# Six lower parts of x move from VectorE to GpSimd in the first forward stage of a Fourier mixer with a feed-forward layer

### What does this kernel compute?

```python
# x: (4, 3008, 256), w_in: (256, 2048), w_out: (2048, 256), all float32
X = np.fft.rfft(x, axis=1)
Yr = X.real @ w_r - X.imag @ w_i + b_r
Yi = X.real @ w_i + X.imag @ w_r + b_i
Yr = np.sign(Yr) * np.maximum(np.abs(Yr) - 0.01, 0.0)   # the same for Yi
y = np.fft.irfft(Yr + 1j * Yi, n=3008, axis=1).reshape(12032, 256)
h = y @ w_in
out = (np.maximum(h, 0.0) + alpha * np.minimum(h, 0.0)) @ w_out
```

### What was edited?

Of the 16 units of the first forward stage, the six in `X_POOL` get their lower part from GpSimd instead of VectorE. The lower parts of the 16 units are counted by two semaphores, one for each engine, and `x_low_wait` waits on the right one. The table of the last pairs (`last_raw`, in the tile `rows`) is still cleared by GpSimd, now between units 7 and 11; its six small loads are issued by SP behind the loads of the mixing weights, instead of by GpSimd.

```diff
+X_POOL = (3, 5, 7, 11, 13, 15)
...
+        def x_low_wait(eng, s):
+
+            if s >= S_HEAD:
+                eng.wait_ge(x_lo_done, s - S_HEAD + 1)
+            elif s in X_POOL:
+                eng.wait_ge(x_low_pool, X_POOL.index(s) + 1)
+            else:
+                eng.wait_ge(x_low_dve, sum(u not in X_POOL for u in range(s + 1)))
...
             def load_head_x(s):
                 if s >= 10:
-                    sp.wait_ge(x_lo_done, s - 9)
+                    x_low_wait(sp, s - 10)
...
             for s in range(S_HEAD):
                 load_head_x(s)
             load_table(0)
...
+            sp.wait_ge(last_zero, 1)
+            for b in range(2 * HEAD_V):
+                load_last(b)
             for p in range(4):
                 load_pair(p)
...
                 product(s_bank(s), [(dft_hi[:, :], hi)], last=False)
                 if s < S_HEAD:
-                    pe.wait_ge(x_lo_done, s + 1)
+                    x_low_wait(pe, s)
                 product(s_bank(s), [(dft_hi[:, :], lo)], first=False, last=False)
...
             for s in range(S_HEAD):
-                split_x(s, True)
+                split_x(s, s not in X_POOL)
...
             def rest_x(s):
                 pool.wait_ge(x_hi_done, s + 1)
-                rest(x_lo[0:NA, s % 2, :], x_place(s), x_hi[0:NA, s % 2, :]).then_inc(x_lo_done, 1)
+                rest(x_lo[0:NA, s % 2, :], x_place(s), x_hi[0:NA, s % 2, :]
+                     ).then_inc(x_low_pool if s < S_HEAD else x_lo_done, 1)
...
-            pool.wait_ge(x_lo_done, 8)
-            pool.memset(last_raw, 0.0).then_inc(last_zero, 1)
-            pool.wait_ge(last_zero, 1)
-            for b in range(2 * HEAD_V):
-                load_last(b)
+            pool.wait_ge(x_zero, 2)
+            for s in X_POOL:
+                if s == 11:
+                    x_low_wait(pool, 6)
+                    x_low_wait(pool, 7)
+                    pool.memset(last_raw, 0.0).then_inc(last_zero, 1)
+                rest_x(s)
             rest_tw(0)
```

More of the change, by code:

```diff
@@ L247, in mixer_kernel @@
         x_zero, back_zero = sem("x_zero"), sem("back_zero")
+        x_low_dve, x_low_pool = sem("x_low_dve"), sem("x_low_pool")
         back_part_done, lo_zero = sem("back_part_done"), sem("lo_zero")
@@ L404, in load_x @@
                     return
-                sp.wait_ge(x_lo_done, max(s - X_RING + 1, S_HEAD))
+                if s - X_RING >= S_HEAD:
+                    x_low_wait(sp, s - X_RING)
+                else:
+                    x_low_wait(sp, S_HEAD - 2)
+                    x_low_wait(sp, S_HEAD - 1)
                 g, b = divmod(2 * s, NB)
@@ L488, in load_ffw, with load_last @@
                              wout_v[:, 2 * w:2 * w + 2, :]).then_inc(ffw_loaded[w % 2], 16)
+            def load_last(b):
+                row = HEAD_V * 2 * DIM
+                sp.dma_start(bass.AP(rows[:, :, :].tensor, b * row + b * NA, [[32 * row, 4], [2 * HEAD_V * NA, PAIRS_END], [1, NA]]),
+                               idft[HEAD_ROWS:HEAD_ROWS + 4 * PAIRS_END, 0:NA].rearrange("(e r) a -> r e a", e=PAIRS_END)
+                               ).then_inc(last_loaded, 16)
             for s in range(S_HEAD):
@@ L1151, in rest_x @@
                 dve.wait_ge(x_hi_done, s + 1)
-                rest(x_lo[0:NA, s % 2, :], x_place(s), x_hi[0:NA, s % 2, :]).then_inc(x_lo_done, 1)
+                rest(x_lo[0:NA, s % 2, :], x_place(s), x_hi[0:NA, s % 2, :]
+                     ).then_inc(x_low_dve if s < S_HEAD else x_lo_done, 1)
             def rest_pair(p):
@@ L1473, in rest_wout @@
                      wout_hi[:, w, :, :].rearrange("p m e -> p (m e)")).then_inc(wout_lo_done, 1)
[L1475 to L1480, removed]
             pool.memset(idft_parts[ROWS:P, 1, :].bitcast(F32), 0.0).then_inc(lo_zero, 1)
```

### Where does the old version spend its time?

One profiled execution on the slowest core, in us unless ns is written; L12 is line 12 of the kernel. 1 busy time (PEld: TensorE's weight loads), 2 busy tenths in 40 slices (PEclk: granted clock), 3 DMA queues, 4 the chain that ended last, 5 costly groups with the idle time before them and its releaser, 6 DMA issues.

```text
span 1366.6 us, 21935 instructions
## 1 busy us (share of the span) xinstructions
PE 1358.5 (99%) x7030; PEld 1162.1 (85%) x7030; DVE 1021.5 (75%) x1889; ACT 765.6 (56%) x1715; POOL 328.8 (24%) x394
## 2 busy tenths in 40 slices
PE   9999999999999999999999999999999999999998
PEld 5997888888888888888888888888888888888887
DVE  7878788898856668989866758888886566556654
ACT  4876556665544455656654445666564444444433
POOL 3535433232102422322300332233220000000000
PEclk9999999999999999999999999999999999999999
DMA  8745523132121541322302343323211121102100
GB/s 271 200 145 179 154 73 79 57 93 58 44 58 49 145 117 55 96 62 70 82 27 50 93 116 73 81 67 87 80 44 43 27 51 39 25 26 51 27 16 16
DMA packets 172165, 106.84 MB, mean 78 GB/s; under 512 B 109294, under 2 KB 147866, under 8 KB 172050
## 3 DMA queue, kind: packets, MB, share of 16 engines
q1 hardware_dynamic: 169369, 101.68, 27.8%
q10 hardware_dynamic: 2409, 3.62, 0.7%
q0 software_dynamic: 272, 0.13, 0.1%
HBM read 67.89 MB, written 37.49 MB: 77 GB/s over the span
## 4 chain that ended last, share of the span: by engine, by line
PE 98%; DVE 1%; issue 0%; ACT 0%; POOL 0%; POOLq 0%; DVEq 0%
PE out_ps L585 41%; PE h_ps L585 39%; PE work_ps L585 12%; PE work_ps L698 2%; PE work_ps L630 2%; PE work_ps L700 1%; PE work_ps L631 1%; PE h_ps L795 1%; DVE x_hi L1146 0%; DVE x_lo L1138 0%; DVE g_lo L1138 0%; PE h_ps L805 0%; DVE g_raw L1242 0%; PE out_ps L795 0%; POOL out_dram L391 0%
## 5 line engine op out<-in xcount | busy, mean ns | idle before, releaser
L999 ACT ACTIVATE rows<-h_ps 128x502 f32<-128x502 f32 (+1 forms) x384 | 225.3, 587 | 510.5 <-PE h_ps L585 510.5
L1242 DVE SCALAR_TENSOR_TENSOR g_raw<-rows,keep,h_ps 128x502 f32<-128x502 f32 (+1 forms) x384 | 280.6, 733 | 267.8 <-ACT rows L999 265.6
L585 PE MATMUL h_ps<-y_hi,win_hi 128*128 128x502 f32 (+1 forms) x768 | 300.3, 391 | 0.4 <-DVE g_raw L1242 0.2
L585 PE MATMUL h_ps<-y_lo,win_hi 128*128 128x502 f32 (+1 forms) x768 | 300.0, 391 | 0.0
L585 PE MATMUL h_ps<-y_hi,win_lo 128*128 128x502 f32 (+1 forms) x768 | 299.2, 390 | 0.0
L585 PE MATMUL out_ps<-g_hi,wout_hi 128*128 128x502 f32 (+1 forms) x736 | 292.8, 398 | 0.2 <-DVE g_lo L1138 0.2
L585 PE MATMUL out_ps<-g_hi,wout_lo 128*128 128x502 f32 (+1 forms) x736 | 287.7, 391 | 0.0
L585 PE MATMUL out_ps<-g_lo,wout_hi 128*128 128x502 f32 (+1 forms) x736 | 286.9, 390 | 0.0
L1138 DVE TENSOR_TENSOR g_lo<-g_raw,g_hi 128x502 fp32r<-128x502 f32 (+1 forms) x384 | 268.0, 698 | 1.8 <-ACT g_hi L1008 1.4
L1008 ACT ACTIVATE g_hi<-g_raw 128x502 fp32r<-128x502 f32 (+1 forms) x384 | 237.1, 617 | 6.7 <-DVE g_raw L1242 5.5
L585 PEld LDWEIGHTS h_ps<-y_hi,win_hi 128*128 128x128 f32 x768 | 145.2, 189 | 30.7 <-issue 1.2
(11 more groups left out here) (195 smaller groups left out, 2117.9 us busy)
## 6 DMA issues: line engine op xcount, KB each, us to landing
pair_raw<-fwd_scratch SPq DMA_DIRECT2D x96, 128.0 KB, 2.3
rows<-inv_scratch SPq DMA_DIRECT2D x61, 192.0 KB, 2.5
table<-in_twiddles_dram SPq DMA_DIRECT2D x28, 384.0 KB, 3.5
inv_scratch<-inv_sb SPq DMA_DIRECT2D x36, 256.0 KB, 2.2
x_raw<-in_x_dram SPq DMA_DIRECT2D x56, 160.0 KB
fwd_scratch<-staging SPq DMA_DIRECT2D x46, 192.0 KB, 2.1
inv_sb<-inv_scratch SPq DMA_DIRECT2D x122, 64.0 KB, 2.4
out_dram<-turned SPq DMA_DIRECT2D x120, 40.0 KB, 1.8
```

The source lines that it names most:

```text
L585: mm = pe.matmul(ps, lhs, rhs, start=(first and n == 0), stop=(last and n == len(terms) - 1), **kw)
L999: act.activation(negpart[:, q % 2, 0:size], h_ps[:, q % 2, 0:size], ACT.Relu, scale=-1.0).then_inc(negpart_done, 1)
L1242: dve.scalar_tensor_tensor(g_raw[:, q % 2, 0:size], negpart[:, q % 2, 0:size], keep[:, m:m + 1], h_ps[:, q % 2, 0:size], ALU.mult, ALU.add ...
```

### What were the times without the change?

| what | value |
|---|---|
| median of 3 runs | 1369.66 us (1368.92 to 1369.67) |
| span of the profiled execution | 1366.6 us |
| PE busy | 1358.5 us, 99% |
| DVE busy | 1021.5 us, 75% |
| ACT busy | 765.6 us, 56% |
| POOL busy | 328.8 us, 24% |
| chain that ended last | PE 98%, DVE 1% |

### What was predicted before the run?

The prediction took the first forward stage's chain of waits through VectorE, with two buffers per part of x, as the bound: six links losing about 0.6 us each sum to 3.6 us, nothing regained behind, giving 1373.3 us, between 1371.0 and 1375.2.

### What happened to the run time?

New time over old: 1.0022, so close to no change.

The changed kernel takes 1371.89 us (median of 13 runs, 1371.26 to 1372.36), the kernel before 1368.94 us (1368.16 to 1369.8): a ratio of 1.0022, 95% interval 1.0013 to 1.0030, so 2.95 us slower. The profiled executions differ by 3.2 us.

A forecast was written before the change was run, and what follows sets the result against it.

The forecast's parts named there:

- The main cause: First forward stage: cast, GpSimd's subtraction and products in series on one of two buffers; six links lose about 0.6 us each.
- One link: First stage, cast to cast two units later: 0.45, handoff 0.1, GpSimd 1.29, then 0.78 and 0.1; 2.72 us, not 2.12.
- the units had to be neighbours on one buffer: First stage: units 3, 5, 7 and 11, 13, 15 are neighbours on one buffer, so their work stands in series.
- its strongest case for the other side: First stage: VectorE's work alone sets the pace, six subtractions, 4.1 us, fall out, giving 1365.5 us; chance of faster 0.07.
- the better case: The strongest case for the other side: 4.1 us leave VectorE's pace in the first stage, 1365.5 us; faster 0.07.
- nothing behind takes the loss up: Behind the first stage: the 30 filling products and the first pair's lower part both move along with the 3.6 us loss.
- the loads on SyncE are worth nothing: The six small loads asked for by SyncE land where VectorE before sat idle for 2.19 us; worth nothing.

### Why was the prediction right?

The change was forecast to cost 3.6 us, 1373.3 us in all with a range of 1371.0 to 1375.2; it cost 2.95 us, 1371.89 us. Of the 1.4 us between the two times, 0.72 us come from the kernel before, which the forecast took at 1369.66 us, the median of three runs, and which is 1368.94 us over 13. The interval of the ratio, 1.0013 to 1.0030, is 1.8 to 4.1 us, so that 3.6 and 2.95 us cannot be told apart by it.

**The main cause is the one foreseen.** With two buffers for each part of x, a unit whose lower part GpSimd computes puts cast, subtraction, products and the next cast on that buffer in series, and GpSimd takes 1.27 us where VectorE took 0.69. One link, from the cast of such a unit to the cast two units later on the same buffer, was forecast at 2.72 us instead of 2.12 and measured 2.69 to 2.70 us in three of six places. Over the whole stage, from the cast of unit 3 to the last product, the time grew from 15.05 to 18.59 us, by 3.54 us, where 3.6 were forecast. That this series is enough by itself was shown by letting ScalarE do the casts that run beside GpSimd: VectorE then idled for 0.34 us ahead of the next cast, the link stayed at 2.65 us, and the kernel took 1371.96 us.

**That the units had to be neighbours on one buffer was wrong.** The prediction put the series down to units 3, 5, 7 and 11, 13, 15 following each other on one buffer. With only units 5, 9 and 13 on GpSimd, and a unit of VectorE on the same buffer between them, the link from unit 13 was still 2.70 us, and that from unit 11, computed by VectorE, 2.12. Nothing won the delay back: the links between kept VectorE's own pace of 1.06 us a unit. Whether more units ahead could win it back was not shown apart from that pace.

**What was missed: VectorE was not relieved.** The prediction took the six subtractions as gone from VectorE, and its strongest case for the other side was that they fall out of VectorE's pace, 4.1 us to the good. They did not fall out: while GpSimd subtracts, VectorE's cast does not go on. The next unit's cast took 1.07 to 1.24 us instead of 0.42 in four of the five places where it met GpSimd's subtraction, and VectorE was busy 1022.2 us after the change, 1021.5 before. So the better case was closed by a cause that was not named. That the forecast stood all the same is luck: the series on the buffer takes about as long as the held VectorE, so the missing term added nothing to it. With four buffers for x, which breaks the series, the link was 2.35 us, still over 2.12, and the kernel took 1370.83 us, against 1369.62 us with four buffers and all subtractions on VectorE. The trace before had the sign, in one cast of this stage that ran beside GpSimd's memset:

```profile
13.37 1.19 POOL L1488 MEMSET rows<- 128x1128 f32 x1 [10.57 <-DVE x_lo L1138]
...
13.62 0.69 DVE L1138 TENSOR_TENSOR x_lo<-turned,x_hi 94x512 fp32r<-94x512 f32 x1
...
14.22 0.62 DVE L1146 CAST x_hi<-turned 94x512 fp32r<-94x512 f32 x1
```

The cast took 0.62 us where its neighbours took 0.42, and ended at 14.84, 0.28 us after the memset; the subtraction beside the same memset kept its 0.69 us.

**That nothing behind takes the loss up held for most of it.** The last unit was 3.20 us late, the second stage 2.83 us: before, its products began 0.10 us after the fillers, behind a wait for the first pair's lower part, and counted 1.53 us in the chain; after the change they followed the fillers at once and counted 1.29. The first pair's lower part moved by only 1.93 us, not by 3.2, mainly because the load of the pair could be issued 2.16 us after the last store was asked for, instead of 3.27; but it then waited behind the 30 filling products. With 25 of them the second stage's products began 0.5 us earlier, counted 0.23 us more, and the kernel's time (1371.61 us) cannot be told from 1371.89.

**That the loads on SyncE are worth nothing stands within the noise.** With the six small loads of the table asked for by SyncE and all subtractions on VectorE the kernel took 1369.45 us, a ratio of 1.0007 with an interval of 0.9997 to 1.0016. No cost can be told, but the median is 0.71 us longer, and a part of the 2.95 us could lie there.

**What lies between 3.6 and 2.95 us** is thus not in the links (3.54 of 3.6) but outside them, and is smaller than the interval. In the profiled execution unit 3's cast came 0.34 us earlier than before (7.36 against 7.70), the second stage gave back 0.37 (3.20 to 2.83), and about as much, 0.4, was lost again behind it (the spans differ by 3.2). The first of these belongs to the execution rather than to the change: none of the moved subtractions comes before unit 3, the three products of unit 1 took 0.63 us each in the execution before and 0.40 to 0.50 after, and with the loads alone, all subtractions on VectorE, the same cast came at 7.18.

### What carries over to other kernels?

Before work is moved from VectorE to GpSimd, look in the trace for VectorE instructions that ran beside one of GpSimd's: if they are longer than their fellows and end just after it, the move may relieve VectorE of little, here of nothing. And count the buffers: where an engine's result is waited for inside a ring of two, its latency and not its share of the work sets the pace, and each slow step costs its full difference, here 0.6 us. It follows, though no run here shows it, that such a move can pay only where neither the ring nor VectorE is what the stage waits for; four buffers together with ScalarE's casts, which would lift both limits here, were not run.

### What did the runs show of the hardware?

VectorE and GpSimd took turns on whole instructions, in both directions, in the pairs listed here but one, VectorE's subtraction beside GpSimd's memset. The held instructions look long, and they end a fixed time after the other engine's: their records seem to begin before the wait.

- VectorE's cast of 94x512 (0.42 us alone) beside GpSimd's subtraction took 1.07 to 1.24 us and ended about 0.28 us after it.
- VectorE's subtraction with both operands in SBUF (0.69 us alone) took 1.64 us and ended 0.55 us after GpSimd's.
- A memset on GpSimd, which reads nothing, held VectorE's cast too: 0.62 us instead of 0.42, and 2.07 us where a subtraction came ahead of it.
- VectorE's subtraction beside that memset was not held: 0.69 us, at 13.62 in the kernel before, within the memset's 13.37 to 14.56.
- The one that started first went through: GpSimd's subtraction, 1.27 us alone, took 1.70 us when VectorE's cast of 128x1128 had begun 0.16 us earlier.
- ScalarE's cast beside the same subtraction was not held (0.63 us): it ended at 19.61 us, 0.17 us before the subtraction did.

The Trainium skill, on its page "SBUF — State Buffer", section "Who interferes with whom", says that VectorE's second pair of SBUF ports is also GpSimd's only one, that a two-port copy or cast, or an operation with two SBUF inputs against a GpSimd operation that reads, takes it as a lock for the whole instruction, and that whichever issues second waits. The traces agree: the ends lie 0.28 and 0.55 us behind GpSimd's, whatever the start, and the memset, which reads nothing, did not hold the subtraction.
